# Attention, router, experts and a gated projection in one kernel: earlier weight quarters, the first h in halves, three slots' rows zeroed ahead, fewer keep-warm products

## The chip, the cores and the metric

The kernel runs on one core of one Trainium2 chip. The metric is the device time of one execution in microseconds (us), given as the median of several runs. The engines have the names of the profile: PE (TensorE, with its weight loads as PEld), DVE (VectorE), ACT (ScalarE), POOL (GpSimd) and SP (SyncE, which here only issues DMAs). Each engine works its own instructions in the order of the program, and waits on semaphores for the others.

## The reference

Three stages follow one another. Attention has batch 2, 8 heads, 768 positions and 64 columns a head; each query sees the first 8 keys and the 96 before it, with a bias that falls with distance. Its output, as 1536 rows of 512, goes to a top-1 router over 8 experts; each expert is a two-layer network with 1024 hidden columns. The third stage multiplies two projections element by element and projects back.

```python
scores = scale * np.matmul(q, k.transpose(0, 1, 3, 2))
scores = np.where(keep, scores + bias, -1000000000.0)
a = softmax(scores); attn_out = a @ v                  # (2, 8, 768, 64)
x = attn_out.transpose(0, 2, 1, 3).reshape(1536, 512)
logits = x @ w_gate;  e_idx = np.argmax(logits, axis=1)
gate_w = softmax(logits)[e_idx];  eom = sigmoid(x @ w_output_gate)
h = np.maximum(x[mask] @ w1[e], 0.0);  ye = h @ w2[e]  # for each expert e
out[mask] = gate_w[mask, None] * eom[mask, e, None] * ye
return (x @ w_a) * (x @ w_b) @ w_out
```

All inputs are float32. The kernel multiplies weights and activations as a high and a low part, so each product of the experts and of the last stage is three matmuls.

## The kernel before, in words

**Attention** runs over 12 tiles of 128 queries, two tiles to an iteration, and over pairs of heads, four steps to a tile, eight (`BODY`) to an iteration. A step's stages are spread over later steps by the lags of L295 (a software pipeline): scores of step j on PE (L661), bias and maximum on DVE (L1084), the exponential on ACT (L845), transposed probabilities (L687) and their copy (L834, or L1114 on DVE), product with the values (L718), then once a tile the transposed output (L698), the router's logits (L704) and the choice of the expert (`choose`, eight small DVE operations from L1024 to L1055). The next step's scores wait until DVE has read the last ones from PSUM (`s_scored`).

Ahead of the first scores PE multiplies a matrix of ones 24 times (`keep_warm`, L589), and 8 times behind each of the first three steps. DVE prepares the bias of the first tile (L983 to L999), then the masks for all others (L1005 to L1010), whose bias it makes between the first scores (L1014).

**Weights of expert 0.** While attention runs, POOL issues loads of `raw` in quarters (`load_quarter`, L470), at the tiles that the table `PACED` names; it issues them between the scatters of tiles (`send`, L511), which are in the same queue. ACT rounds an eighth to the high part (L858), DVE subtracts for the low part (L1152), at the steps `HIGH_AT` and `LOW_AT` of an iteration; `PARTS_BEFORE` says how many eighths are done before each iteration. ACT's first eighth of a half waits until all four quarters of it have landed (`s_raw[m]` at 64).

**From attention to the experts.** Each tile's rows are scattered to `x_sorted` in DRAM, to the region of their expert. A slot is 128 rows of one region; rows behind a region's end are zeroed (`pad_rows`), by SP for experts 0 to 3 and by POOL for 4 to 7. The table that names each slot's rows is made on DVE (L1201 to L1224) once all experts are chosen. Slot 0 closes early, and its products up (`up_half`, to 1024 columns h) fall into the last steps of attention; the rest of it follows the count of the experts (L739):

```python
            up_half(1, *first_up).then_inc(s_mm1, 1)
            ...
            transpose_h(0)
            ...
            pe.wait_ge(s_hTl, 1)
            ...
            down_part(range(6), *first_down)
            pe.wait_ge(s_sx1, 16)
            transpose_x(slot_x1)
            down_part(range(6, KF1), *first_down).then_inc(s_mm2, 1)
            slot_up(1, second)
```

Between them ACT applies the relu to all of h (L880) and rounds its transpose (L890), and DVE takes the low part (L1179). Slot 1's load is issued by SP (L383) behind two of its pads, slot 2's behind all eight. Then a loop takes slot after slot; here there are 16, and the weights of the next expert are loaded and split beside them. The last stage is three chunks of 512 rows; neither is touched by the change.

## Time and profile before

| what | value |
|---|---|
| median of 3 runs | 646.21 us (645.7 to 654.02) |
| profiled execution, its own time | 649.33 us |
| its span, first to last instruction | 647.7 us |
| PE busy | 619.1 us, 96% |
| DVE, ACT, POOL busy | 275.0, 264.9, 94.4 us |
| PE in the chain that ended last | 82% |
| mean granted clock of PE | 0.987 |

The span is some 1.6 us shorter than the execution's own time. A PEclk of 1.00 is 2.4 GHz and 0.50 is 1.2 GHz. Attention lasts to about 132 us, the slots of the experts to about 340 us, and the last stage takes the rest. A row of the timeline is merged where instructions follow closely; in brackets stands the idle time of the engine before it and what ended it.

### The profile page before, as it was taken

Reading aid. Unit: us, or ns where it says so; the run is one execution under the profiler, and the core shown is the slowest. Engines: PE = TensorE matmul, PEld = TensorE weight load, DVE = VectorE, ACT = ScalarE, POOL = GpSimd, SP = SyncE. Lnnn points to the kernel's source line nnn. Section 1 sums busy time; section 2 is a strip of 40 time slices with the busy share of each in tenths; the row PEclk is TensorE's granted clock in tenths of the full one; section 3 lists DMA queues with packets and bytes.
Section 4 is the critical chain, followed back from the end, with each engine's and each line's share of the span. In section 5 each row is a group of like instructions: output and inputs, shape, how many; then the busy total and the mean of one; then the engine's idle time right before and its main releaser. Section 6 shows DMA issues by size and latency. Waiting matters only on the chain.

```text
span 647.7 us, 10741 instructions
## 1 busy us (share of the span) xinstructions
PE 619.1 (96%) x3342; PEld 504.0 (78%) x3343; DVE 275.0 (42%) x662; ACT 264.9 (41%) x501; POOL 94.4 (15%) x190
## 2 busy tenths in 40 slices
PE   8999989978999999999899999999999999999996
PEld 7766666766788888888788888888888878888884
DVE  6688768775554554556425411130211112211110
ACT  2778667635555655657435311122211113111112
POOL 3043324531000001002203200005000002000002
PEclk9999979979999999999999999999999999999998
DMA  8778958765757657656932100004000001000001
GB/s 232 212 196 240 260 171 265 234 203 197 274 166 247 223 175 241 218 189 215 356 126 97 50 1 0 1 1 130 0 0 0 0 0 65 0 0 0 0 0 65
DMA packets 37100, 81.77 MB, mean 126 GB/s; under 512 B 3024, under 2 KB 14416, under 8 KB 36688
## 3 DMA queue, kind: packets, MB, share of 16 engines
q0 software_dynamic: 13072, 53.51, 24.1%
q1 hardware_dynamic: 24000, 27.91, 15.2%
q8 instruction: 14, 0.23, 0.2%
q14 instruction: 14, 0.11, 0.1%
HBM read 65.37 MB, written 16.04 MB: 126 GB/s over the span
## 4 chain that ended last, share of the span: by engine, by line
PE 82%; DVE 7%; DMA 5%; issue 3%; ACT 2%; POOL 1%; ACTq 0%; POOLq 0%; SPq 0%; DVEq 0%
PE wide L605 14%; PE wide L607 13%; PE wide L606 13%; PE bank L605 9%; PE bank L607 9%; PE bank L606 9%; PE bank L661 3%; DVE score L1084 2%; PE bank L687 2%; DMA slot_x<-x_sorted 2%; PE wide L589 2%; PE wide L704 2%; PE wide L639 2%; DMA raw<-wab_in 1%; PE wide L718 1%
## 5 line engine op out<-in xcount | busy, mean ns | idle before, releaser
L607 PE MATMUL wide<-ffn_xT,wbuf 128*128 128x512 f32 x288 | 112.0, 389 | 0.0
L605 PE MATMUL wide<-ffn_xT,wbuf 128*128 128x512 f32 x288 | 112.0, 389 | 0.0
L606 PE MATMUL wide<-ffn_xT,wbuf 128*128 128x512 f32 x288 | 112.0, 389 | 0.0
L1266 DVE TENSOR_TENSOR prod<-wide,a_sb 128x512 f32<-128x512 f32 x36 | 24.9, 691 | 195.4 <-ACT a_sb L944 195.4
L944 ACT ACTIVATE a_sb<-wide 128x512 f32<-128x512 f32 x36 | 21.5, 597 | 187.4 <-PE wide L607 187.4
L1166 DVE TENSOR_TENSOR wbuf<-raw,wbuf 128x2048 f32 (+1 forms) x36 | 80.9, 2288 | 33.9 <-ACT wbuf L868 33.2
L868 ACT ACTIVATE wbuf<-raw 128x2048 f32 (+1 forms) x36 | 66.9, 1907 | 16.5 <-issue 7.6
L606 PEld LDWEIGHTS wide<-ffn_xT,wbuf 128*128 128x128 f32 x288 | 54.1, 188 | 11.2
L607 PEld LDWEIGHTS wide<-ffn_xT,wbuf 128*128 128x128 f32 x288 | 54.1, 188 | 11.2
L605 PEld LDWEIGHTS wide<-ffn_xT,wbuf 128*128 128x128 f32 x288 | 54.0, 188 | 11.2
L845 ACT ACTIVATE prob<-score,negmax 128x256 f32<-128x256 f32 x96 | 47.8, 501 | 22.5 <-DVE negmax L1084 22.2
L605 PE MATMUL bank<-wbuf,slot_hT 128*128 (+1 forms) x128 | 52.6, 411 | 2.8 <-DVE slot_hT L1179 2.8
L605 PE MATMUL wide<-wbuf,slot_xT 128*128 (+1 forms) x128 | 51.4, 402 | 3.3 <-DVE slot_xT L1174 2.1
L607 PE MATMUL bank<-wbuf,slot_hT 128*128 (+1 forms) x128 | 51.0, 399 | 0.0
L606 PE MATMUL bank<-wbuf,slot_hT 128*128 (+1 forms) x128 | 50.8, 397 | 0.0
L607 PE MATMUL wide<-wbuf,slot_xT 128*128 (+1 forms) x128 | 50.1, 391 | 0.0
L606 PE MATMUL wide<-wbuf,slot_xT 128*128 (+1 forms) x128 | 49.9, 390 | 0.0
L563 POOL DMA_INDIRECT out<-out_sb,home x12 | 11.7, 974 | 260.8 <-ACT out_sb L965 257.5
L1179 DVE TENSOR_TENSOR slot_hT<-wide,slot_hT 128x1024 fp32r<-128x1024 f32 x16 | 19.6, 1224 | 59.0 <-ACT slot_hT L890 59.0
L1084 DVE CUSTOM_DVE_ANT_0 score<-bank,bias 128x256 f32<-128x256 f32 x96 | 37.2, 421 | 13.6 <-PE bank L661 11.3
L661 PE MATMUL bank<-k_sb,q_sb 64*128 64x256 f32 x192 | 34.8, 440 | 6.0 <-DVE negmax L1084 5.4
L605 PE MATMUL bank<-wbuf,prod_s 128*128 128x512 f32 x96 | 37.3, 389 | 0.0
(178 smaller groups left out, 999.7 us busy)
## 6 DMA issues: line engine op xcount, KB each, us to landing
raw<-w_in POOLq DMA_DIRECT2D x12, 2048.0 KB, 9.6
raw<-w_in POOLq DMA_DIRECT2D x16, 512.0 KB, 5.7
raw<-wab_in POOLq DMA_DIRECT2D x3, 2048.0 KB, 10.7
k_sb<-k_in SPq DMA_DIRECT2D x12, 448.0 KB, 6.3
slot_x<-x_sorted SPq DMA_DIRECT2D x17, 257.0 KB, 2.8
y_sorted<-slot_y SPq DMA_DIRECT2D x16, 257.0 KB, 6.3
y_sorted<-zeros SPq DMA_DIRECT2D x12, 257.0 KB, 5.3
q_sb<-q_in SPq DMA_DIRECT2D x12, 256.0 KB, 4.9
```

Source lines behind the costliest of these rows:

```text
L589: nc.tensor.matmul(x_ps[:, 0:P], ones[:], ones[:], start=True, stop=True)
L605: nc.tensor.matmul(out, left[0], right[0], start=first, stop=False)
L606: nc.tensor.matmul(out, left[0], right[1], start=False, stop=False)
L607: return nc.tensor.matmul(out, left[1], right[0], start=False, stop=last)
L661: last = nc.tensor.matmul(score_ps[e][:, 0:COLS], q_sb[rows, par, c, :], k_sb[rows, par, :, c, :], start=True, stop=True)
L845: nc.scalar.activation(prob[:, x, :], score[:, x, :], ACT.Exp, bias=negmax[:, x:x + 1], scale=-1.0, accum_out=rowsum[:, par, 2 * c + e:2 * ...
L868: nc.scalar.activation(dst, src if len(dst.shape) == 2 else src.unsqueeze(1), ACT.Copy).then_inc(s_hi[m], 1)
L944: nc.scalar.activation(a_sb[:], ab_ps[f % 2][0], ACT.Copy).then_inc(s_ac, 1)
L1084: nc.vector.tensor_tensor_reduce(out=score[:, x, :], in0=score_ps[e][:, 0:COLS], in1=bias[:, variant, h, :], scale=-SCALE, scalar=-3.0 * M ...
L1166: last = V.tensor_tensor(low[..., o:o + PART], src if len(hi.shape) == 2 else src.unsqueeze(1), hi, ALU.subtract)
L1179: V.tensor_tensor(slot_hT[:, 1].rearrange("p k n -> p (k n)"), hT_ps[:], slot_hT[:, 0].rearrange("p k n -> p (k n)").bitcast(F32), ALU.sub ...
L1266: V.tensor_tensor(prod[:, f % 2, :], ab_ps[f % 2][1], a_sb[:], ALU.mult).then_inc(s_g, 1)
```

## The change

It has nine parts.

- **Start.** 17 products ahead of the first scores in place of 24, and 2 behind each of the first three steps in place of 8. The router's weights `wg` are loaded behind the first tile's q, k and v, with a semaphore of their own, so that DVE waits for the two numbers alone.
- **Masks of the other tiles** go from DVE to POOL, ahead of `zeros`; the first tile's bias is made for two heads ahead of the first scores and two more behind each step's, and the others' bias two heads at a step behind steps 3 to 6.
- **Quarters.** The second half's four loads are issued at tiles 0 to 3 in place of 2 to 5, the next piece's from tile 5 on; eighths are done four to an iteration in iterations 1 to 4.
- **Rows zeroed ahead.** Six blocks of `x_sorted` (three of region 0, two of 1, one of 2) are zeroed behind the first loads, in place of one, so that slots 1 and 2 are loaded without a wait for any pad. SP's pads (3, then 0 to 2) come behind the loads of slots 1 and 2, and it waits for all eight ahead of its loop.
- **First h in halves.** Relu, transposes, high and low part of slot 0's h are done for 512 columns at a time, between other products.
- **Order behind it.** Five of the eight down products run ahead of slot 1's transposes, two behind them and one behind slot 2's. ACT does one half of its next weight conversion ahead of the first relu and the other behind the second rounding.
- **Choice.** `choose(0, ...)`, which scales the logits at one step and ranks them at the next, stands behind the scores of its step.
- **Waits** on POOL for DVE's converted numbers (`s_wide`), on DVE for the masks (`s_masks`), on PE for the halves.
- DVE's first half of the low part stands in the middle of the table's operations, the second behind them.

The first place is PE from the count of the experts (L739, then L775) to slot 1's transposes (L595, then L626); `wide` holds h and its transpose, `bank` the output of the down product. Before:

```order
L739 MATMUL bank<-chosen_sum,ones_r 128x8
L605 MATMUL wide<-wbuf,slot_xT 128x512
L606 MATMUL wide<-wbuf,slot_xT 128x512
L607 MATMUL wide<-wbuf,slot_xT 128x512
...
L639 MATMUL wide<-ident,slot_h 128x128 x8
L745 TENSOR_LOAD table
L745 ISA x2
L746 TENSOR_LOAD table
L746 ISA x2
L605 MATMUL bank<-wbuf,slot_hT 128x512
L606 MATMUL bank<-wbuf,slot_hT 128x512
L607 MATMUL bank<-wbuf,slot_hT 128x512
...
L595 MATMUL bank<-ident,slot_x_56 128x128 x4
```

Now (each "..." leaves out further products of the same three rows):

```order
L775 MATMUL bank<-chosen_sum,ones_r 128x8
L636 MATMUL wide<-wbuf,slot_xT 128x512
L637 MATMUL wide<-wbuf,slot_xT 128x512
...
L669 MATMUL wide<-ident,slot_h 128x128 x4
L636 MATMUL wide<-wbuf,slot_xT 128x512
L637 MATMUL wide<-wbuf,slot_xT 128x512
...
L669 MATMUL wide<-ident,slot_h 128x128 x4
L636 MATMUL bank<-wbuf,slot_hT 128x512
L637 MATMUL bank<-wbuf,slot_hT 128x512
L638 MATMUL bank<-wbuf,slot_hT 128x512
...
L790 TENSOR_LOAD table
...
L626 MATMUL bank<-ident,slot_x_56 128x128 x4
```

The eight transposes stand in two fours with the last up products between them, and the table is read behind five down products and no longer ahead of the first.

The second place is DVE in the first step at which logits are scaled, in the first tile of iteration 1; `ISA` on `score` is the biased score with its maximum. Before:

```order
L1024 TENSOR_TENSOR scaled<-wide,rden 128x128
L1084 ISA score,negmax<-bank,bias 128x256
L1084 ISA negmax 128x1
...
L1029 TENSOR_REDUCE logit<-scaled 128x16
L1034 TENSOR_REDUCE top<-logit 128x1
L1035 TENSOR_SCALAR pre<-logit 128x8
L1039 TENSOR_SCALAR pre<-logit,top 128x8
L1043 SCALAR_TENSOR_TENSOR cand<-pre,c_rank 128x8
L1084 ISA score,negmax<-bank,bias 128x256
```

Now:

```order
L1139 ISA score,negmax<-bank,bias 128x256
L1139 ISA negmax 128x1
L1078 TENSOR_TENSOR scaled<-wide,rden 128x128
L1083 TENSOR_REDUCE logit<-scaled 128x16
L1088 TENSOR_REDUCE top<-logit 128x1
L1089 TENSOR_SCALAR pre<-logit 128x8
L1093 TENSOR_SCALAR pre<-logit,top 128x8
L1139 ISA score,negmax<-bank,bias 128x256
...
L1097 SCALAR_TENSOR_TENSOR cand<-pre,c_rank 128x8
L1176 COPY probT<-bank 128x512
```

The scaling of the logits went from ahead of the two scores to the place between them and the reduction that reads it, and the ranking (`cand`) went behind the next step's scores.

The third place is POOL ahead of the first quarter; `tmp` holds the masks. Before:

```order
L437 AFFINE_SELECT lower<-ones 128x128
L450 MEMSET zeros 128x514
L447 IOTA c_rank 128x8
L447 IOTA c_start 128x8
L447 IOTA c_region 128x8
```

Now:

```order
L453 AFFINE_SELECT lower<-ones 128x128
L471 TENSOR_SCALAR tmp<-tmp,nums 128x32
L472 TENSOR_SCALAR tmp<-tmp 128x224
L473 TENSOR_SCALAR tmp<-tmp,nums 128x224
L475 TENSOR_TENSOR tmp<-tmp 128x224
L477 TENSOR_SCALAR tmp<-tmp,nums 128x32
L478 TENSOR_TENSOR tmp<-tmp 128x224
L480 TENSOR_SCALAR tmp<-tmp 128x256
L481 MEMSET zeros 128x514
L463 IOTA c_rank 128x8
```

Seven mask operations stand ahead of the memset of `zeros`, and with it ahead of everything that POOL issues.

```diff
--- before.py
+++ after.py
...
 CLOSED = 9
+EARLY_SLOTS = 3
...
 HALF = 4096
-WARM_UP = 24
+WARM_UP = 17
...
         HIGH_AT, LOW_AT = (1, 3, 5, 6), (2, 4, 6, 7)
-        PARTS_BEFORE = (0, 0, 3, 6, 10, 14, 16)
+        PARTS_BEFORE = (0, 0, 4, 8, 12, 16, 16)
...
             sp.dma_start(nums_i[:], nums_d).then_inc(s_small, 16)
-            sp.dma_start(wg[:], wg_d).then_inc(s_small, 16)
...
                     load_tile(b, par, par, True, b * QT + par - 2 if b else None)
+                    if b == 0 and par == 0:
+                        sp.dma_start(wg[:], wg_d).then_inc(s_gates, 16)
...
                         sp.wait_ge(s_const, 6)
-                        sp.dma_start(x_sorted[0:P, :], zeros[:]).then_inc(s_blank, 16)
+                        for e in range(EARLY_SLOTS):
+                            for i in range(EARLY_SLOTS - e):
+                                sp.dma_start(x_sorted[e * REGION + i * P:e * REGION + (i + 1) * P, :],
+                                             zeros[:]).then_inc(s_blank, 16)
...
             sp.dma_start(slot_x[:], x_sorted[0:P, :]).then_inc(s_sx, 16)
-            sp.wait_ge(s_padi, 1)
-            for e in range(E // 2):
-                pad_rows(sp, e)
...
                 sp.wait_ge(s_scat[par], 16 * (T // 2))
-            for e in range(2):
-                sp.wait_ge(s_pads[e], 16)
             sp.wait_ge(s_table, 1)
-            n = sp.value_load(table[0:1, 2 * SLOTS:2 * SLOTS + 1], min_val=E, max_val=MAX_SLOTS)
             load_slot(1, slot_x1, s_sx1)
-            for e in range(2, E):
-                sp.wait_ge(s_pads[e], 16)
...
             load_slot(2, slot_x, s_sx)
+            n = sp.value_load(table[0:1, 2 * SLOTS:2 * SLOTS + 1], min_val=E, max_val=MAX_SLOTS)
+            sp.wait_ge(s_padi, 1)
+            pad_rows(sp, EARLY_SLOTS)
+            sp.wait_ge(s_sx1, 16)
+            sp.wait_ge(s_sx, 32)
+            for e in range(EARLY_SLOTS):
+                pad_rows(sp, e)
+            for e in range(E):
+                sp.wait_ge(s_pads[e], 16)
...
+            pool.wait_ge(s_wide, 1)
...
+            rel, col = tmp[:, 0, :], tmp[:, 1, :]
+            kept, dist, less = tmp[:, 5, :], tmp[:, 6, :], tmp[:, 7, :]
...
+            G.tensor_scalar(kept, kept, -1.0, -MASKED / SCALE, ALU.add, ALU.mult).then_inc(s_masks, 1)
...
-            PACED = {2: ((1, 0),), 3: ((1, 1),), 4: ((1, 2),), 5: ((1, 3),), 6: ((2, 0),), 7: ((2, 1),),
-                     8: ((2, 2), (2, 3)), 9: ((3, 0), (3, 1)), 10: ((3, 2), (3, 3))}
+            PACED = {0: ((1, 0),), 1: ((1, 1),), 2: ((1, 2),), 3: ((1, 3),), 5: ((2, 0),), 6: ((2, 1),), 7: ((2, 2),),
+                     8: ((2, 3),), 9: ((3, 0), (3, 1)), 10: ((3, 2), (3, 3))}
...
                 if t == 0:
-                    pool.wait_ge(s_blank, 16)
+                    pool.wait_ge(s_blank, 16 * EARLY_SLOTS * (EARLY_SLOTS + 1) // 2)
...
-            def up_half(n, hi, lo):
-                for k in range(KD):
+            def up_half(n, hi, lo, ks=range(KD)):
+                for k in ks:
...
+            def transpose_first(ks):
+                for k in ks:
+                    last = nc.tensor.transpose(hT_ps[:, k * P:(k + 1) * P], slot_h[:, k * P:(k + 1) * P], ident[:])
+                return last
...
                         if first and j < 3:
-                            keep_warm(8)
+                            keep_warm(2)
...
                         if first:
-                            pe.wait_ge(s_small, 32)
+                            pe.wait_ge(s_gates, 16)
...
             pe.wait_ge(s_first_lo[0], FIRST_PARTS)
-            up_half(0, *first_up)
+            up_half(0, *first_up).then_inc(s_first_up, 1)
...
             nc.tensor.matmul(count_ps, ones_r[:], chosen_sum[:, T % 2, :], start=True, stop=True).then_inc(s_count, 1)
-            up_half(1, *first_up).then_inc(s_mm1, 1)
+            up_half(1, *first_up, range(3))
             pe.wait_ge(s_x, T)
+            pe.wait_ge(s_first_relu, 1)
+            transpose_first(range(0, KF1 // 2)).then_inc(s_first_hT, 1)
+            up_half(1, *first_up, range(3, KD)).then_inc(s_mm1, 1)
             pe.wait_ge(s_rankc, T)
-            transpose_h(0)
+            pe.wait_ge(s_relu, 1)
+            transpose_first(range(KF1 // 2, KF1)).then_inc(s_hT, 1)
+            pe.wait_ge(s_first_hTl, 1)
+            pe.wait_ge(s_first_lo[1], FIRST_PARTS)
+            down_part(range(KF1 // 2), *first_down)
+            pe.wait_ge(s_hTl, 1)
+            down_part(range(KF1 // 2, 5), *first_down)
...
             second = pe.value_load(table[0:1, 1:2], min_val=0, max_val=E - 1)
-            pe.wait_ge(s_hTl, 1)
-            pe.wait_ge(s_first_lo[1], FIRST_PARTS)
-            down_part(range(6), *first_down)
...
             transpose_x(slot_x1)
-            down_part(range(6, KF1), *first_down).then_inc(s_mm2, 1)
+            down_part(range(5, KF1 - 1), *first_down)
...
             transpose_x(slot_x)
+            down_part(range(KF1 - 1, KF1), *first_down).then_inc(s_mm2, 1)
...
-            def convert(n, m, high, size=HALF):
+            def convert(n, m, high, size=HALF, parts=(0, 1)):
...
                 act.wait_ge(s_raw[m], 16 * n + 112)
-                for o in range(0, size, PART):
+                for o in range(parts[0] * PART, min(size, (parts[-1] + 1) * PART), PART):
...
             act.sem_inc(s_ys, 16)
-            convert(1, 0, wbuf[:, 1, 0, 0, :])
-            relu(0)
-            split_h(0)
...
+            def relu_first(n):
+                return nc.scalar.activation(slot_h[:, n * 512:n * 512 + 512], h_ps[:, n * 512:n * 512 + 512], ACT.Relu)
...
+            def high_first(n):
+                return nc.scalar.activation(slot_hT[:, 0, n * 4:n * 4 + 4].rearrange("p k n -> p (k n)"),
+                                            hT_ps[:, n * 512:n * 512 + 512], ACT.Copy)
...
+            convert(1, 0, wbuf[:, 1, 0, 0, :], parts=(0,))
+            act.wait_ge(s_first_up, 1)
+            relu_first(0).then_inc(s_first_relu, 1)
+            act.wait_ge(s_first_hT, 1)
+            high_first(0).then_inc(s_first_hTh, 1)
+            act.wait_ge(s_mm1, 1)
+            relu_first(1).then_inc(s_relu, 1)
+            act.wait_ge(s_hT, 1)
+            high_first(1).then_inc(s_hTh, 1)
+            convert(1, 0, wbuf[:, 1, 0, 0, :], parts=(1,))
...
             dve.wait_ge(s_const, 2)
-            dve.wait_ge(s_small, 32)
-            then(nc.vector.tensor_copy(nums[:], nums_i[:]))
+            dve.wait_ge(s_small, 16)
+            nc.vector.tensor_copy(nums[:], nums_i[:]).then_inc(s_wide, 1)
+            dve.wait_ge(s_wide, 1)
...
             then(nc.vector.scalar_tensor_tensor(loc, glob, n_loc, loc, ALU.mult, ALU.add))
-            for h in range(H):
...
+            def bias_of_first(h):
                 slope = 2.0 ** (-8.0 * (h + 1) / H)
-                last = nc.vector.scalar_tensor_tensor(bias[:, 0, h, P:COLS], loc, -slope / SCALE, add,
-                                                      ALU.mult, ALU.add)
...
-            rel, col = tmp[:, 0, :], tmp[:, 1, :]
-            kept, dist, less = tmp[:, 5, :], tmp[:, 6, :], tmp[:, 7, :]
...
-            then(nc.vector.tensor_scalar(kept, kept, -1.0, -MASKED / SCALE, ALU.add, ALU.mult))
+                nc.vector.scalar_tensor_tensor(bias[:, 0, h, P:COLS], loc, -slope / SCALE, add, ALU.mult,
+                                               ALU.add).then_inc(s_bias0, 1)
...
+            for h in range(2):
+                bias_of_first(h)
+            kept, dist = tmp[:, 5, :], tmp[:, 6, :]
...
                     u = BODY * it + j
-                    choose(0, it, j, first, tail)
-                    if first and j == PAIRS:
-                        dve.wait_ge(s_bias, H)
+                    if first and j < PAIRS:
+                        dve.wait_ge(s_bias0, 2 * j + 2)
+                    elif first:
+                        dve.wait_ge(s_bias, 2 * (j - PAIRS) + 2)
...
                                 accum_out=negmax[:, x:x + 1]).then_inc(s_scored, 1)
-                            if first and j < PAIRS:
-                                bias_of_others(h)
+                    if first and j < PAIRS - 1:
+                        for h in (2 * j + 2, 2 * j + 3):
+                            bias_of_first(h)
+                    if first and PAIRS - 1 <= j < BODY - 1:
+                        if j == PAIRS - 1:
+                            dve.wait_ge(s_masks, MASKS)
+                        for h in (2 * (j - PAIRS) + 2, 2 * (j - PAIRS) + 3):
+                            bias_of_others(h)
+                    choose(0, it, j, first, tail)
...
+            def low_first(n):
+                return V.tensor_tensor(slot_hT[:, 1, n * 4:n * 4 + 4].rearrange("p k n -> p (k n)"),
+                                       hT_ps[:, n * 512:n * 512 + 512],
+                                       slot_hT[:, 0, n * 4:n * 4 + 4].rearrange("p k n -> p (k n)").bitcast(F32),
+                                       ALU.subtract)
...
             then(V.tensor_tensor(by_slot[1], by_slot[0], slots.unsqueeze(1).broadcast_to([P, SLOTS, E]), ALU.mult))
+            dve.wait_ge(s_first_hTh, 1)
+            low_first(0).then_inc(s_first_hTl, 1)
...
-            split_h(0)
+            dve.wait_ge(s_hTh, 1)
+            low_first(1).then_inc(s_hTl, 1)
```

## Rows read from the trace of the kernel before

**Rows 1.** timeline of the first 20 us: start us, us, engine, line, what, [idle before <-releaser]

```profile
2.69 7.06 PE L589 MATMUL wide<-ones 128*128 128x128 f32 x48 [2.69 <-POOL lower L437]
3.63 0.34 DVE L983 CAST nums<-nums_i 128x4 f32<-128x4 int32 x1 [1.48 <-DMA wg<-wg_in]
...
6.78 1.70 DVE L999 SCALAR_TENSOR_TENSOR bias<-tmp 128x128 f32<-128x128 f32 x8
9.68 0.70 PE L661 MATMUL bank<-k_sb,q_sb 64*128 64x256 f32 x4
...
15.54 2.05 PE L589 MATMUL wide<-ones 128*128 128x128 f32 x16
```

**Rows 2.** first load of the keys, issued at 2.77 us, by its line

```profile
DMA to landing us min/median/max: 4.8/4.8/4.8
```

**Rows 3.** stretches of 2 us: length, busy PE, PEld, DVE, ACT, POOL, then PEclk, DMA, GB/s

```profile
84.00:86.00 2.00, 2.00 (x13) 1.65 (x11) 0.29 (x1) 1.27 (x5) 1.74 (x2) 0.56 0.95 287
...
90.00:92.00 2.00, 2.00 (x13) 1.44 (x13) 1.18 (x6) 1.42 (x5) 0.00 (x0) 0.73 0.00 0
```

**Rows 4.** chain that ended last, whole span: start us, us, what

```profile
19.68 0.70 PE bank L661 x4
...
24.94 0.70 PE bank L661 x4
...
35.44 0.44 PE wide L698 x4
...
62.59 0.44 PE wide L698 x4
...
95.39 0.44 PE wide L698 x4
```

**Rows 5.** timeline of 74 to 84 us, where a quarter is waited for

```profile
74.10 0.79 POOL L470 DMA_DIRECT2D raw<-w_in  x1
...
80.71 0.63 ACT L858 ACTIVATE wbuf<-raw 128x512 fp32r<-128x512 f32 x1 [3.08 <-DMA raw<-w_in]
...
83.38 0.66 PE L698 MATMUL wide<-ident,oT 128*128 128x128 f32 x4 [2.74 <-ACT oT L827]
```

**Rows 6.** timeline of DVE, 96 to 100 us, two steps of an odd tile

```profile
96.91 0.29 DVE L1024 TENSOR_TENSOR scaled<-wide,rden 128x128 f32<-128x128 f32 x1 [0.92 <-PE wide L704]
97.67 0.42 DVE L1084 CUSTOM_DVE_ANT_0 score<-bank,bias 128x256 f32<-128x256 f32 x1 [0.46 <-PE bank L661]
...
99.78 0.42 DVE L1084 CUSTOM_DVE_ANT_0 score<-bank,bias 128x256 f32<-128x256 f32 x1
```

**Rows 7.** timeline of 134 to 143 us, from the last scatter to slot 1

```profile
134.41 1.10 POOL L511 DMA_INDIRECT x_sorted<-x_cur,posi  x1 [0.99 <-DVE ends_i L1200]
134.62 3.99 SPq L333 DMA_DIRECT2D x_sorted<-zeros  x4
...
135.80 1.02 ACT L880 ACTIVATE slot_h<-wide 128x1024 f32<-128x1024 f32 x1 [0.82 <-PE wide L607]
...
137.57 0.16 DVE L1224 CAST table<-few 128x1 int32<-128x1 f32 x1
...
139.13 1.22 DVE L1179 TENSOR_TENSOR slot_hT<-wide,slot_hT 128x1024 fp32r<-128x1024 f32 x1 [1.40 <-ACT slot_hT L890]
...
142.68 4.33 SPq L383 DMA_DIRECT2D slot_x<-x_sorted  x2
```

**Rows 8.** chain of waits of the stretch 126 to 170 us

```profile
147.24 0.44 PE bank L595 x4
...
149.39 0.49 PE wide L605
149.88 0.23 PE wide L606
```

**Rows 9.** landings by line: the last scatter, L511; slot 1's load, L383

```profile
DMA to landing us min/median/max: 4.9/4.9/4.9
...
DMA to landing us min/median/max: 3.3/3.3/3.3
```

27 lines of the change are left out of this document (21 added, 6 removed).

## The prediction

> **What bounds the kernel.** I read the busy shares first: PE is busy nearly throughout, every other engine less than half. So time can come only from PE, where it waits, works at the lower clock, or does work that is not needed. The 40 slices then show PE below nine tenths in the attention stage and full in the last stage, with the granted clock low in two places. The chain of waits and the timeline give the places that this change touches; from slot 2 on PE is fed without long gaps, so I take what is won before it as won at the end.
>
> 1. The start. Warm-up products hold PE until the first scores at 9.68 us [rows 1], though the keys, issued at 2.77 us, had landed by 7.6 [rows 2]. Eight more stand behind each of three steps.
> 2. Around 80 us. The quarter issued at 74.10 is used at 80.71; ACT waits 3.08 us for it, and PE stands for 2.74 us [rows 5]; then its clock is at 1.2 GHz from about 84 to 91 us [rows 3].
> 3. The first slot. Relu, transposes, rounding and subtraction run one after another from 135.80 to 140.35 us, and the eighteen down products between them and slot 1's transposes at 147.24 take 0.38 us each on average, where one at the full clock takes 0.23 [rows 7, 8].
>
> **Start.** 48 passes of the warm-up take 7.06 us, later ones 2.05 for 16 [rows 1]. Seven products are 14 passes, 1.8 us: the first scores move from 9.68 to about 7.9, where the keys are just there. DVE converts the numbers at 3.63, for which it waited on wg [rows 1]; it now starts about a microsecond earlier and prepares until 6.78 less that, plus two of the eight biases that took 1.70 us together, 0.4: ready near 6.2, so it does not bind. Steps 0 to 3 are then paced by PE and DVE handing scores to each other. That pace is (24.94 − 19.68)/3 = 1.75 us [rows 4], against 2.6 now. Step 4 comes at 7.9 + 4 × 1.75 = 14.9 in place of 19.68: 4.8 us. From this I take 0.5: the bias of the others (twice as wide as those of 1.70/8 = 0.21, so 0.8 us for two) now stands ahead of the copy of step 5, which PE waits for. **Term: 4.3.** The ends: 4.8 if that is hidden, 1.7 if the clock falls once among the sparser products (its price is below).
>
> Work moved on POOL and SP: the seven masks stand ahead of the first quarter, which is needed an iteration later, and their results are needed only behind the scores of step 3, near 14 us. The six blocks zeroed are 1.5 MB behind the loads of tile 1, and the next loads are due only at step 4; nobody waits for them before the first scatter. I cost both at nothing. If the masks took over 1.5 us each, that cover would be gone, and DVE would hold step 4.
>
> **Quarters.** The last quarter of the second half is issued two tiles sooner and wanted one tile sooner, so it lands one tile earlier against its need, 9 us, where 3.08 were missing [rows 5]. The stall goes, and with it the slow clock behind it. Three tiles take 95.39 − 62.59 = 32.8 us across the stall and 62.59 − 35.44 = 27.15 ahead of it [rows 4]. **Term: 5.6**, of which 3.1 are the wait and 2.5 the clock. What is late next is nothing here: all later loads keep their place or come sooner. The ends are 3.1, if only the wait shows in an ordinary run, and 5.6.
>
> **Choice behind the scores.** DVE scales logits in an idle gap: it waits 0.92 us for PE before it, and 0.46 after it before the scores [rows 6]. Moved behind the scores, the 0.29 us stand in a stretch where DVE works without a gap up to the next scores at 99.78 and PE waits for DVE. That costs about 0.3 in each odd tile that has an eighth in the same step (four), 0.15 in each even one (five), less 0.4 for the eighths gone from the last iteration. **Term: −1.7.** The ends are 0, if PE's own gaps take it, and −2.8.
>
> **First h in halves.** On the clock of before: the up products end at 135.8 [rows 7] plus 0.5 for the four transposes now between them; relu of the second half (half of 1.02) and four transposes end near 137.5, the first half's parts being ready by then. Relu, transposes and rounding of one half thus lie beside products of the other. Fifteen down products at 0.23 end at 141.0. Slot 1's load no longer waits for pads. The last scatter was issued at 134.41 and took 4.9 us [rows 7, 9]: 139.3, a little behind the table (137.73, now half of 1.22 later). Four pads, each with a number read ahead of its issue, were issued within 3.99 us [rows 7], so a read and an issue take 1.2 at most; I allow 0.8, an estimate: 140.1 in place of 142.68; it lands 3.3 us later [rows 9], at 143.4. From slot 1's transposes to its up products before were 149.39 − 147.24 = 2.15 us [rows 8]; so they start at 145.6 in place of 149.39. **Term: 3.8**, with the clock at 2.4 GHz. So PE still waits here, now for the load, from 141.0 to 143.4. The ends: 5.0, if without the pads beside it the scatter takes a microsecond less; 0.6, if the clock falls: some seven microseconds at half speed, 3.5, less what falls into waits.
>
> **Sum.** 4.3 + 5.6 − 1.7 + 3.8 = 12.0 us. The profiled execution took 649.33 us, so its like would take 637.3. The median of the runs is 3.1 us below it, 646.21; from there 634.2.
>
> **A rule that speaks against the cut warm-up.** When PE had stood for 2.74 us, its clock read 1.2 GHz, and full attention work went on for about seven microseconds before it read 2.4 again [rows 3, 5]. The Trainium skill, TensorE: Matmul & The Clock Gate, section "What's actually happening", says that the throttled clock is the default and that activity releases it. By that rule, on which the trace agrees, fewer products at the start and idle time before slot 1 are both exposures; it gives the second rival below.
>
> **Rivals.**
> 1. *One fall of the clock*, at the start or before slot 1. For it: 2.74 us of standing were followed by one [rows 3, 5], and the wait I expect before slot 1 is 2.4. Against it: it is shorter, and products at full rate stand on both sides. A fall costs 2.5 [rows 4] to 3.2: 634.2 + 2.9 = 637.1.
> 2. *The stall of 80 us is smaller in ordinary runs.* The profiled execution is 3.1 us above the median, about the price of one fall. Then 2.5 less is won: 636.7.
> 3. *Slot 3 waits for the pads.* SP now waits for slots 1 and 2 and for all eight pads ahead of the loop that loads slot 3. I put them at 152 to 154 us, the tag that this load waits for at about 153. It decides from there; up to 1.2 us: 635.4.
> 4. *Slower than before.* With 2 products in a step in place of 8, PE works about 1.2 of 1.75 us in the first steps (0.70 and a quarter of 2.05). If its clock falls there and attention alone does not lift it for long, each tile takes some 3 us more (an iteration at the low clock loses 6). It is against the rise near 91 us, made by attention alone [rows 3]. It decides from five tiles at the low clock, more than 12 us; with six falls or eight tiles, 658 us.
> 5. *The change does not do what it says* in one part: halves in PE's order, but the chain is still set by the load of slot 1. That is already in the sum; if slot 1's load came no earlier, 2.6 less: 636.8.
>
> **Numbers.** The forecast, all terms and no fall: 0.42, 634.2. Rival 1: 0.28. Rivals 2, 3 and 5 together: 0.22. Rival 4: 0.03. All terms at their upper ends (4.8 + 5.6 + 0 + 5.0 = 15.4, 630.8): 0.05. The lower ends (1.7 + 3.1 − 2.8 + 0.6 = 2.6) give 643.6, which needs all at once. The range 630.8 to 640.5 reaches over rivals 1 to 3 and one of them together with another, and leaves the slow end and the rare cases outside. A measurement of this kernel tells about 2% from no change, 12.9 us: 633.3. The forecast lies just above. Of its 0.42 I give 0.27 to below 633.3, with the upper ends and some of the small rivals 0.36. Within 2%: 0.60. Slower by 2%: 0.04, rival 4 and what I have not seen.
>
> **What the profile would show.** First scores near 8 us and step 4 near 15: the start. No idle row of ACT for raw, and no low clock between 70 and 90: the quarters. Three tiles at 27.2 us if the choice costs nothing, at about 27.9 with my term. The down products of slot 0 at 0.23 us each; slot 1's up products starting 3.8 us sooner against the count of the experts; a PEclk of 0.50 there means rival 1. An idle row on slot 3's load ended by the pads is rival 3. What would make me wrong: another wait for raw, a clock that falls at the start, or a last stage that does not move along with what was won.

## The result, and the profile after

The changed kernel takes 645.29 us (median of 20 runs, 639.79 to 648.67), the kernel before beside it 647.6 (20 runs). The ratio is 0.9947, interval 0.9926 to 0.9967. The ratio is made of runs taken side by side and gives 3.4 us won; the two medians differ by 2.3. Forecast were 12.0. None of the 20 runs reached the predicted 634.2. The profiled execution took 643.03 us, 6.3 less than that of before; it lies 2.3 us under its kernel's median, and that of before 1.7 over its own, so the profiles show more won than the runs.

From its page, PE's busy time, PE in 40 slices of 16 us, and the granted clock:

```profile
PE 611.5 (95%) x3292; PEld 496.5 (77%) x3293; DVE 273.5 (43%) x657; ACT 264.8 (41%) x503; POOL 98.2 (15%) x197
PE   7799999988999999999999999999999999999995
PEclk9899999999999999999999999999999999999999
```

The low clock near 80 us is gone, but one stands now in the second slice. The timeline of SP and PE shows why (start us, us, what, idle time before it and what ended it):

```profile
8.06 4.02 SPq L383 DMA_DIRECT2D x_sorted<-zeros  x6
16.16 0.41 SPq L360 DMA_DIRECT2D k_sb<-k_in  x1
24.14 0.98 PE L740 MATMUL wide<-wg,oT 128*128 128x32 f32 x8
28.86 1.23 PE L697 MATMUL bank<-k_sb,q_sb 64*128 64x256 f32 x4 [3.74 <-DMA k_sb<-k_in]
```

The keys of tile 2, issued at 16.16, land only 12.7 us later, and PE stands 3.74 us. The windows of that stretch (busy time of the engines, then clock, share of the DMA engines, GB/s):

```profile
26.00:28.00 2.00, 0.00 (x0) 0.00 (x0) 0.00 (x0) 0.00 (x0) 0.00 (x0) 1.00 1.11 298
28.00:30.00 2.00, 1.15 (x4) 0.51 (x4) 0.00 (x0) 0.00 (x0) 0.00 (x0) 0.70 1.06 349
30.00:32.00 2.00, 2.00 (x20) 1.66 (x18) 1.62 (x9) 1.09 (x4) 0.00 (x0) 0.50 0.72 227
32.00:34.00 2.00, 1.95 (x14) 1.38 (x16) 1.17 (x7) 0.63 (x2) 0.00 (x0) 0.94 0.00 1
```

All engines stand while the DMA engines are full, and when PE begins again it is at 1.2 GHz. The chain of waits gives the last product row of tiles (tile 1, 4, 7 and the last), to be read against [rows 4], where tile 1's stood at 35.44:

```profile
37.87 0.44 PE wide L734 x4
65.70 0.47 PE wide L734 x4
93.16 0.44 PE wide L734 x4
126.12 0.63 PE wide L734 x4
```

The last tile's in the kernel before:

```profile
128.40 0.63 PE wide L698 x4
```

And the way to the slots, as in [rows 7, 8]:

```profile
134.72 0.63 PE L669 MATMUL wide<-ident,slot_h 128*128 128x128 f32 x4 [0.78 <-ACT slot_h L949]
140.59 0.66 PE L626 MATMUL bank<-ident,slot_x 128*128 128x128 f32 x4 [1.80 <-DMA slot_x<-x_sorted]
143.17 0.49 PE L636 MATMUL wide<-wbuf,slot_xT 128*128 x1 [0.53 <-DVE slot_xT L1236]
158.90 0.66 PE L626 MATMUL bank<-ident,slot_x 128*128 128x128 f32 x4 [0.79 <-DMA slot_x<-x_sorted]
```

Slot 1's products start 6.2 us sooner than at 149.39 [rows 8], and slot 3's and the end 6.3 and 6.4 us sooner: what is won ahead of the slots is won at the end.

| stretch of the two profiled runs | before | after | won |
|---|---|---|---|
| scores of step 4 | 19.68 | 16.52 | 3.2 |
| from there to tile 1's output | 15.76 | 21.35 | −5.6 |
| from there to the last tile's | 92.96 | 88.25 | 4.7 |
| from there to slot 1's products | 20.99 | 17.05 | 3.9 |

The loss of 5.6 us has no term in the prediction.

### The profile page after: what moved, and what is told of

Same layout as the page of the kernel before. It is cut to its first block, busy times and chain, and to the rows that moved or that the text cites. A ratio compares the mean times of both kernels' runs of the same rounds, so it can differ in the third digit from the quotient of the medians.

```text
span 641.3 us, 10656 instructions
## 1 busy us (share of the span) xinstructions
PE 611.5 (95%) x3292; PEld 496.5 (77%) x3293; DVE 273.5 (43%) x657; ACT 264.8 (41%) x503; POOL 98.2 (15%) x197
## 4 chain that ended last, share of the span: by engine, by line
PE 77%; DVE 10%; DMA 5%; issue 4%; ACT 1%; POOL 1%; DVEq 1%; ACTq 0%; POOLq 0%; SPq 0%
PE wide L636 14%; PE wide L638 14%; PE wide L637 14%; PE bank L636 8%; PE bank L638 8%; PE bank L637 8%; DVE score L1139 3%; PE bank L697 3%; DMA k_sb<-k_in 2%; DMA raw<-wout_in 2%; PE bank L723 2%; PE wide L740 2%; DVE wbuf L1228 1%; PE wide L675 1%; DMA slot_x<-x_sorted 1%
## 5 line engine op out<-in xcount | busy, mean ns | idle before, releaser
L638 PEld LDWEIGHTS wide<-ffn_xT,wbuf 128*128 128x128 f32 x288 | 54.1, 188 | 11.1
L636 PE MATMUL bank<-wbuf,slot_hT 128*128 (+1 forms) x128 | 51.6, 403 | 0.4 <-DVE slot_hT L1241 0.4
L638 PE MATMUL bank<-wbuf,slot_hT 128*128 (+1 forms) x128 | 50.1, 392 | 0.0
L637 PE MATMUL bank<-wbuf,slot_hT 128*128 (+1 forms) x128 | 49.9, 390 | 0.0
L697 PE MATMUL bank<-k_sb,q_sb 64*128 64x256 f32 x192 | 34.4, 435 | 11.9 <-DVE negmax L1139 7.1
```

The source lines that it names most:

```text
L636: nc.tensor.matmul(out, left[0], right[0], start=first, stop=False)
L637: nc.tensor.matmul(out, left[0], right[1], start=False, stop=False)
L638: return nc.tensor.matmul(out, left[1], right[0], start=False, stop=last)
L697: last = nc.tensor.matmul(score_ps[e][:, 0:COLS], q_sb[rows, par, c, :], k_sb[rows, par, :, c, :], start=True, stop=True)
```

## Experiments on the lost 5.6 us

Six blocks zeroed are 1.5 MB, asked for from 8.06 us on; the raw quarters, 0.5 MB each, now also start in the first tiles. Three kernels move the one, the other, or both.

**Blocks late.** The six stand between the loads of tile 3's keys and values, at 24 us (the loop of SP over the first batch is written out for it):

```diff
-                    if b == 0 and par:
-                        sp.wait_ge(s_const, 6)
-                        for e in range(EARLY_SLOTS): ...
+                    load_tile(b, 2 * it + par, par, False, b * QT + 2 * it + par - 2,
+                              zero_early if it == 1 and par else None)
```

> The changed kernel, with the six blocks of x_sorted zeroed behind the loads of q and k of tile 3 (about 25 us) and not behind those of tile 1 (8 to 12 us). Theory Q (the queue): tile 2's keys, which took 12.65 us from issue to landing in the changed kernel, wait behind the 1.5 MB that are written there; at the some 330 GB/s that the queues move they cost 4 to 5 us. Then the keys land within 8 us of their issue, PE's wait of 3.74 us on them is at most 0.5, no granted clock of 0.50 is seen between 24 and 34 us, and the time is 4 to 7 us below the changed kernel: a ratio to the kernel before of 0.984 to 0.989. Rival A (asked too early): the first 30 us are full of loads anyway, and keys asked for 2.8 us sooner only wait longer; then the keys still take 11 us or more and the ratio stays at 0.993 to 0.996.

Measured: 638.59 us (636.94 to 639.59), ratio 0.9832 (0.9786 to 0.9877), 10.9 us won. In its timeline, its windows and its chain of waits:

```profile
24.85 0.70 PE L707 MATMUL bank<-k_sb,q_sb 64*128 64x256 f32 x4
```

```profile
26.00:28.00 2.00, 1.96 (x23) 1.38 (x19) 1.93 (x12) 1.15 (x5) 0.00 (x0) 1.00 1.04 204
```

```profile
120.67 0.63 PE wide L744 x4
```

The scores of tile 2 come 4.0 us sooner, with no wait and no low clock, and the last tile's output 5.45 us sooner. The keys landed 5.7 us behind their issue at 15.64. The quarters stand on POOL's queue, were not moved, and yet landed in 4.5 us (median of five) in place of 8.7. The first scatter now waits 7.0 us for the blocks, and in the other kernels with late blocks up to 8.7.

That wait isn't free. It holds POOL, whose next `denoms`, which DVE needs, comes late. In this profile DVE waits 0.80 us for it and PE loses nothing; in two of the kernels below, with late blocks too, the wait reaches PE (the timelines of e19_wait_later and e12_late_h_whole):

```profile
43.41 0.20 DVE L1214 RECIPROCAL denoms<-denoms 128x8 f32<-128x8 f32 x1 [1.72 <-POOL denoms L538]
45.37 0.70 PE L707 MATMUL bank<-k_sb,q_sb 64*128 64x256 f32 x4 [0.89 <-DVE negmax L1150]
```

```profile
47.56 0.20 DVE L1198 RECIPROCAL denoms<-denoms 128x8 f32<-128x8 f32 x1 [2.78 <-POOL denoms L538]
49.32 0.70 PE L707 MATMUL bank<-k_sb,q_sb 64*128 64x256 f32 x4 [1.36 <-DVE negmax L1135]
```

**Quarters later**, `PACED` with the second half's quarters at tiles 1, 2 and 3, the last two together; alone, and with the blocks late:

```diff
-            PACED = {0: ((1, 0),), 1: ((1, 1),), 2: ((1, 2),), 3: ((1, 3),),
+            PACED = {1: ((1, 0),), 2: ((1, 1),), 3: ((1, 2), (1, 3)),
```

> The changed kernel, with the second half's quarters issued at tiles 1, 2, 3 and 3 in place of 0, 1, 2 and 3, so that none stands in the first 25 us. Theory Q: 0.5 MB less ahead of tile 2's keys is 1.5 us; the wait on the keys goes from 3.7 to about 2.2 us, and since the clock may then stay up the time falls by 1.5 to 4 us: ratio 0.989 to 0.993. Rival A: nothing moves, 0.994 to 0.996. A wait of ACT for raw in iteration 3 would show that the two quarters at tile 3 come too late.

> The two edits together: zeros behind the loads of tile 3, quarters at tiles 1, 2, 3 and 3. Theory Q: tile 2's keys land within 7 us, no wait of PE on them, no slow clock; the start then gives the 4 us that the prediction had for it: 5 to 8 us below the changed kernel, ratio 0.982 to 0.987. Rival A: the ratio is above 0.991.

Measured: 642.07 us, 0.9884 (0.9832 to 0.9935), and 639.91, 0.9852 (0.9803 to 0.9901). With the quarters alone moved PE still waits:

```profile
27.62 1.23 PE L697 MATMUL bank<-k_sb,q_sb 64*128 64x256 f32 x4 [2.69 <-DMA k_sb<-k_in]
```

Against the 3.74 of the changed kernel that is a microsecond less; against the 5.2 to 5.9 of the three later profiles with early blocks and early quarters it is up to 3. Moved beside late blocks, they bring nothing that can be told.

**Bytes or order?** The same blocks asked for at the same time, on ACT's queue:

```diff
+            act.wait_ge(s_const, 6)
+            for e in range(EARLY_SLOTS):
+                for i in range(EARLY_SLOTS - e):
+                    act.dma_start(x_sorted[...], zeros[:]).then_inc(s_blank, 16)
```

> The changed kernel with the same six zeroed blocks asked for at the same time, but on ScalarE's queue instead of SyncE's. Theory Bytes (1.5 MB that the sixteen engines must move, whichever queue they stand on): keys of tile 2 still land about 28 us, PE waits for them 3 us or more, and the ratio to the kernel before is that of the changed kernel, 0.992 to 0.996. Rival Order (the keys stand behind the blocks on one queue): the keys land within 7 us of their issue, by 23 us, PE doesn't wait, and the ratio is that of the kernel with the blocks late, 0.983 to 0.986.

Measured: 646.07 us, 0.9948 (0.9929 to 0.9968), like the changed kernel.

```profile
30.11 1.22 PE L691 MATMUL bank<-k_sb,q_sb 64*128 64x256 f32 x4 [5.21 <-DMA k_sb<-k_in]
```

No block stood ahead of the keys on SP's queue, and they still took 14.1 us. Rival Order falls: the blocks cost what they cost on whichever queue they stand. That they do so by their number of bytes, and not because they are writes to DRAM, isn't separated from this; "the bytes" below stands for both. The Trainium skill, DMA: Bandwidth & Descriptors, section "Issuing engines are not separate DMA queues", says that transfers of all issuing engines run on the same DMA engines and interleave; this trace agrees.

**Half of them early**, three blocks at 8 us, three at 24:

> The changed kernel with three of the six blocks at their early place and three behind the keys of tile 3. Theory Bytes (what stands ahead of the keys of tile 2 is 0.77 MB less, some 2.4 us at 320 GB/s): PE waits about 1 us for the keys in place of 3.74 and its clock stays up, so most of the 5.5 us comes back: ratio 0.983 to 0.986. Rival Threshold (any blocks beside the raw quarters keep the keys late by over 2 us): ratio 0.990 or more, with a low clock near 30 us.

Measured: 638.98 us, 0.9862 (0.9836 to 0.9888). The keys landed 6.6 us behind their issue, and the scores came at 24.85, without a wait. So 0.77 MB fit, 1.5 MB do not.

**The blocks on the kernel before**, nothing else of the change:

> The kernel before with one part of the change: six zeroed blocks in place of one behind the loads of tile 1, nothing else. Theory Bytes with its point (the blocks cost only where the next keys are asked for before the blocks have left the queues): here the keys of tile 2 are asked for at 18.97 us, 2.8 us later than in the changed kernel, no quarters are moved beside the blocks, and the scores that need them come at about 26.5; so PE waits less than 1 us for them, and the ratio to the kernel before is 0.999 to 1.001. Rival (the blocks cost their time in any kernel): PE waits 2 us or more, and the ratio is 1.004 or more.

Measured: 649.72 us, 1.003 (1.0014 to 1.0046), above what was expected. At the keys theory was right: tile 2's scores came at 27.90, with no wait, against 27.85. In the profile the kernel is 1.0 us longer, and that microsecond lies at slot 3's load, which landed 8.7 us behind its issue in place of 7.5, while PE stood 2.1 us for it in place of 0.9. Whether the blocks cause that, I can't show. The measured interval also reaches the 1.004 of the rival, whose other sign, a wait of 2 us for the keys, is absent. The 5.6 us are thus a matter of what was changed together. Two things differ in the changed kernel: its faster start asks for the keys 2.8 us sooner, and a fifth quarter, at 19.25 us, is asked for before they have landed, where the kernel before asks for its fourth only at 22.4. Which of the two does how much was not run.

## Experiments on the terms of the sum

**Quarters alone** on the kernel before (`PACED` and `PARTS_BEFORE` as changed):

> The kernel before with one part of the change: the raw quarters at the changed kernel's places, nothing else. Theory (the term of 5.6 us): the wait for raw and the low clock behind it were in every run of the kernel before, so both go; the PEclk between 70 and 92 us reads 1.00, the profiled span is 5.6 us shorter, and the ratio to the kernel before is 0.991 (0.989 to 0.993). Rival A (only the wait is in an ordinary run): the ratio is 0.995. Rival B (the early quarters crowd the loads of the first tiles, as the trace of the changed kernel shows with six blocks beside them): less than 2 us is won, a ratio of 0.997 or more, and the keys of tile 2 land more than 9 us behind their issue in place of 6.9.

Measured: 644.28 us, 0.9914 (0.9885 to 0.9943): 5.6 us in ordinary runs. In its windows and its chain:

```profile
80.00:92.00 12.00, 11.56 (x106) 9.01 (x104) 9.99 (x50) 10.01 (x33) 4.59 (x13) 1.00 0.83 248
```

```profile
36.27 0.44 PE wide L698 x4
122.98 0.63 PE wide L698 x4
```

The clock stays at 2.4 GHz, and there are 86.71 us between the last two rows in place of 92.96: 6.25 in the profile. Rivals A and B fall. Its whole span, though, is only 3.3 us shorter than before's, where 5.6 were expected: its first scores came 0.84 us later, at 10.52, and its clock was low for a while near 305 us, far behind the quarters.

**The choice ahead of the scores again**, on the changed kernel and with the blocks late:

```diff
+                    choose(0, it, j, first, tail)
                     if first and j < PAIRS:
...
-                    choose(0, it, j, first, tail)
```

> The changed kernel, with the first call of the choice ahead of the scores of its step again, as before. Theory C (the scaling moved from an idle gap of DVE into its busy stretch): three tiles take 27.15 us in place of 27.3 to 27.8, and the time is 1 to 2 us below the changed kernel, ratio 0.9915 to 0.9935. Rival N (no cost): the three tiles stay and the ratio is within 0.001 of the changed kernel's 0.9947. Rival G (a gain): where PE delivers the logits late the scores wait behind the scaling, and the ratio is 0.996 or more.

> The changed kernel with the six blocks late (behind the keys of tile 3) and the choice ahead of the scores, as before. Theory C (the choice behind the scores costs 0.3 us in an odd tile and some 0.15 in an even one, 1.7 in all at most): 1 to 1.7 us less than with the blocks late alone, a ratio to the kernel before of 0.981 (0.979 to 0.983); a pair of tiles takes 18.0 to 18.1 us in place of 18.4. Rival N (its place makes no difference): 0.9832, as with the blocks late alone. Rival G (the place behind the scores is a gain): 0.985 or more.

Measured: 644.09 us, 0.9916 (0.9886 to 0.9945), and 637.81, 0.9823 (0.9797 to 0.9849). In times alone that is at the edge of what can be told, 1.2 and 0.8 us below their like. In the chain of the first, tile 1's and the last tile's output:

```profile
39.77 0.44 PE wide L734 x4
126.50 0.63 PE wide L734 x4
```

86.73 us in place of 88.25: the place behind the scores costs 1.5 us. With late blocks in both, the whole way from step 4 to the last tile is 103.05 us in place of 104.35: 1.3.

**h whole**, with the blocks late; the loads of slots 1 and 2 as changed:

```diff
-            pe.wait_ge(s_first_relu, 1)
-            transpose_first(range(0, KF1 // 2)).then_inc(s_first_hT, 1)
...
+            transpose_h(0)
...
+            down_part(range(6), *first_down)
```

> The changed kernel with the six blocks late and the first h made whole, as the kernel before does it; the loads of slots 1 and 2 still don't wait for the pads. Theory (the term of 3.8 us, and more where the wait is longer): slot 1's up products start 1 to 2.5 us later, since the whole relu, transposes and rounding stand again in front of the down products, while the load of slot 1 lands as early as with halves and is no longer what PE waits for; the ratio is 0.986 (0.985 to 0.988) against 0.9832 with the blocks late alone. Rival F (PE stands long enough for its clock to fall, as in the kernel before): PEclk reads 0.5 to 0.7 in one stretch of 124 to 140 us, 3.8 to 6 us are lost, a ratio of 0.989 to 0.992. Rival N (the load alone set the start of slot 1): no change, 0.983.

Measured: 645.99 us (9 runs, 643.28 to 651.09), 0.9928 (0.9896 to 0.996); 6.2 us more than with halves by the ratios. Its timeline:

```profile
137.06 0.79 PE L646 MATMUL bank<-wbuf,slot_hT 128*128 128x512 f32 x1 [2.38 <-DVE slot_hT L1237]
146.20 0.49 PE L646 MATMUL wide<-wbuf,slot_xT 128*128 x1 [0.32 <-DVE slot_xT L1232]
163.98 1.11 PE L636 MATMUL bank<-ident,slot_x 128*128 128x128 f32 x4 [2.86 <-DMA slot_x<-x_sorted]
```

PE stands for 2.38 us, its clock is low from 136 to 142 us and reads 0.50 up to 140, and slot 1's products come 21.2 us behind the last tile's output, against 17.07 with halves and the blocks late: 4.1 us. Rival F is right in kind. Three more losses of this run are not h's own for certain: slot 3's load landed 9.5 us behind its issue, PE stood 2.86 us and was slow again behind it; the clock was low from 12 to 20 us (below); and PE stood 1.36 us at 49.32 (above). So the 6.2 us by the ratios are more than h's share. Against the kernel before, where the same stretch took 20.99 us, the early load of slot 1 won nothing as long as h was whole. Halves without the early load were not run, so the two are shown together only.

**Keep-warm products as before** (24 and 8), with the blocks late:

> The changed kernel with the six blocks late, and the keep-warm products of the kernel before: 24 products (48 passes) ahead of the first scores and 8 in each of the first steps, in place of 17 and 2. Theory (the traces: first scores at 9.4 in both kernels, step 4 at 16.5 against 19.7): step 4 3 us later, the last tile and the end 2.6 to 3.2 us later, a ratio to the kernel before of 0.988 against 0.983. Rival P (the term of 4.3 us as predicted): 0.990. Rival K (nothing is won at the start, as the keys or DVE set it): 0.983 to 0.984.

Measured: 641.51 us, 0.9911 (0.9877 to 0.9944), the last tile's output at 124.84 in place of 120.67: 4.2 us in the profile, 5.1 by the ratios, 2.9 by the medians of runs on two chips. The 4.2 are on the high side: the 48 passes took 7.96 us in this profile, against 7.06 in that of before. The ratio lies behind both what I expected, 0.988, and rival P's 0.990; the term of the prediction, 4.3, lies among the three figures.

## Experiments on the start

With the masks on POOL, DVE's first score started behind POOL's last constant in every profiled run up to here. **13 warm-up products** in place of 17, with blocks late and the choice ahead:

> The changed kernel with the six blocks late, the choice ahead of the scores, and 13 products (26 passes) ahead of the first scores in place of 17 (34 passes). Theory (the first passes are slow until about 8 us, so eight passes fewer bring the scores as far forward as the keys allow): first scores near 8 us, the end 0.5 to 1.2 us earlier than with 17, ratio 0.981 against 0.9823. Rival G (fewer products let the granted clock fall in the first steps, as one run of the kernel with h whole showed from 12 to 20 us): 3 us or more are lost in many runs, ratio 0.986 or more, and PEclk reads 0.5 to 0.7 between 12 and 20 us.

Measured: 637.69 us, 0.9844 (0.9817 to 0.9871): nothing won. Its timeline:

```profile
7.97 0.70 PE L707 MATMUL bank<-k_sb,q_sb 64*128 64x256 f32 x4
9.80 0.29 POOL L505 CAST lower_r<-lower 128x128 fp32r<-128x128 f32 x1
10.28 0.42 DVE L1150 CUSTOM_DVE_ANT_0 score<-bank,bias 128x256 f32<-128x256 f32 x1 [3.17 <-POOL lower_r L505]
11.12 0.70 PE L707 MATMUL bank<-k_sb,q_sb 64*128 64x256 f32 x4 [1.80 <-DVE negmax L1150]
```

The first products are there at 8.7; DVE starts at 10.28, and PE stands. DVE has a wait for `s_const` at 9 (L1218 of the changed kernel) ahead of its first step. Five of the nine are made ahead of the masks; the last four, of which `lower_r` is the last, and the number tables that DVE also waits for (`s_numbers`) come behind them. A shared port was the rival: that DVE's score can't run while POOL works. **The wait moved** behind the scores of the fourth step, with 13 products and with 17:

```diff
-            dve.wait_ge(s_numbers, NUMBERS)
-            dve.wait_ge(s_const, 9)
...
                         if j == PAIRS - 1:
                             dve.wait_ge(s_masks, MASKS)
+                            dve.wait_ge(s_numbers, NUMBERS)
+                            dve.wait_ge(s_const, 9)
```

> Blocks late, choice ahead, 13 warm-up products, and VectorE's wait for GpSimd's nine constants moved from ahead of the first step to behind the scores of the fourth. Theory W (that wait, behind the seven masks that the change put ahead of the constants on GpSimd, holds VectorE's first score until 10.3 us): the first score starts within 0.6 us of the end of PE's first products, near 9.1 us, the scores of step 4 come at 15.2 in place of 16.4, and the end is 1 to 1.3 us earlier than with 13 products alone, a ratio to the kernel before of 0.980 to 0.982; no run shows a low clock between 12 and 20 us, as PE no longer stands for 1.8 us. Rival S (the two engines share a port and the score waits for GpSimd to be idle): the first score still starts 0.2 us behind the last of GpSimd's constants, near 10.3 us, and no time is won.

> The same with 17 warm-up products: blocks late, choice ahead, VectorE's wait for the constants behind the scores of the fourth step. Theory W: where the low rate of the warm-up lasts till 8 us, nothing is won (its products end at 10.0 us, as the constants do), where it ends at 6 us, 1.5; on the median 0.3 to 0.8 us less than the same kernel with the wait ahead. Rival S: no difference.

> Blocks late and choice ahead once more, beside the two with the later wait and the changed kernel on one chip: 637.8 us within 1, some 7.5 us under the changed kernel.

> The changed kernel once more on the same chip as the others: 645.3 us within 1. Theory Bytes says that it lies 5 to 8 us over the kernel with the blocks late and the choice ahead (5.5 for the keys, 0.7 to 1.1 for the choice).

Measured on one chip: 635.59 us (633.74 to 637.43), 636.98, 639.6 and 646.68; ratios 0.9795 (0.9766 to 0.9824), 0.9803 (0.9774 to 0.9832), 0.9847 (0.9815 to 0.9879) and 0.9954 (0.9933 to 0.9974). All four missed the figures expected for them: the first won a little more, its step 4 at 14.19 us and not 15.2; the second lies 2.6 us under the third and not 0.3 to 0.8; the third and the fourth are 1.8 and 1.4 us above their earlier medians, the distance between them 7.1 where 7.5 was expected. The first of them in the timeline:

```profile
7.19 0.70 PE L707 MATMUL bank<-k_sb,q_sb 64*128 64x256 f32 x4
8.09 0.42 DVE L1150 CUSTOM_DVE_ANT_0 score<-bank,bias 128x256 f32<-128x256 f32 x1 [1.03 <-PE bank L707]
```

The score follows the products at once, though POOL is busy beside it: the port falls, the wait stands. With 13 products it is 2.05% under the kernel before and 11.1 us under the changed one, and it beats both.

From the first scores to those of step 4, the two profiles with the wait moved take 7.00 us each. With the wait ahead it is 8.41 with 13 products, so there the wait costs 1.4 us; with 17 it is 7.15 in both profiles of the changed kernel, 7.47 and 7.28 in e1_zeros_late and e11_late_ahead, so there it costs 0.15 to 0.5. Another 0.8 us of the gain with 13 products is no effect of the wait: the warm-up products went faster in that profile (first scores at 7.19, not 7.97).

The repeat of blocks late and choice ahead shows in its timeline and its windows what the wait did beside its own length:

```profile
11.08 0.70 PE L707 MATMUL bank<-k_sb,q_sb 64*128 64x256 f32 x4 [1.58 <-DVE negmax L1150]
```

```profile
12.00:20.00 8.00, 7.62 (x40) 4.92 (x41) 4.21 (x21) 4.36 (x14) 1.08 (x2) 0.57 0.80 240
```

Its warm-up ended early, at 8.2 us, PE stood, and the clock was low until 20 us: 10.01 us from the first scores to step 4. So with 17 products the wait costs little where the warm-up lasts and about 3 us where it ends early. How often each comes in ordinary runs isn't known: the intervals 0.9803 and 0.9847 overlap, and the same kernel read 0.9823 on the other chip, so the 2.6 us between the medians are an effect whose size stays open.

## Why the prediction was wrong, by its own steps

- **Work costed at nothing** is the step that failed. Of the six blocks it said that "the next loads are due only at step 4; nobody waits for them before the first scatter". Nobody waits for the blocks, but the keys of tile 2, asked for behind them, wait with them: 5.6 us in the profile. Some 0.35 of it is the bias moved behind step 5, for which the start term already had 0.5 (with late blocks the stretch takes 15.95 us, before 15.60); the rest are the keys and the clock behind them. In the four profiled runs with early blocks and early quarters the keys landed 12.7, 14.3, 14.8 and 14.1 us behind their issue, so the first profile was the mildest. By the ratios, which are of different chips and good to about 3 us, blocks late bring 7.4 us of the missing 8.6. The cover named was a time at which loads are due; what was needed was the bytes in flight at that time. The keys are asked for at 16.16 us and wanted near 24.85, and with late blocks they land in 5.7, so some 3 us were free. The blocks, issued by 11.4 us, landed 7.8 to 11.9 us behind their issue, the last of them past 21.7: in flight beside the keys.
- **Masks on POOL**, in the same step. Their own results come in time, and they took 0.4 to 1.0 us each, under the 1.5 named as the limit. But they stand ahead of the last four constants and of the number tables, which DVE awaits ahead of its first step. That wait was in the program and was not looked up: what stands behind a moved piece on its own engine is late too. In the changed kernel's two profiles it costs 0.15 us; with late blocks 0.3 to 0.5 where the warm-up lasts, 1.2 to 1.4 by itself where it ends early (PE's stand of 1.58 or 1.80 less the usual 0.39), and about 3 where the clock falls behind it.
- **Start**, 4.3: step 4 came 3.2 us sooner, at 16.52 and not 14.9. First scores came at 9.4, not 7.9: the 34 passes took 6.72 us, since their slow rate lasted until about 8.4 us, in the profile of before until 5.8. The term was scaled from one run of that rate. Later passes take 0.112 us each, so seven products fewer are 1.6 us at the full rate, not 1.8.
- **Quarters**, 5.6: 6.25 in the profile, 5.6 in the runs' ratio.
- **Choice**, −1.7: −1.5 in one pair of profiles, −1.3 in the other.
- **First h in halves**, 3.8: 3.9, with the wait for the load, 1.80 us, where it was put, and the clock at 2.4 GHz. In all four profiled kernels with h whole PE stood 2.37 or 2.38 us ahead of the down products, and the clock fell to 0.50 behind it; with halves it didn't fall there.
- **Sum.** 3.2 − 5.6 + 6.25 − 1.5 + 3.9 = 6.25, and 6.2 were won up to slot 1. Without the −5.6 it would be 11.9. These are sums of one pair of profiles, the changed one with the mildest wait for keys; ordinary runs won less. In the repeat of the changed kernel the scores of tile 2 came at 31.09 and not 28.86.
- **Rivals.** The fall of the clock came, but at neither of the two places of rival 1: behind the wait for the keys. Rival 2 falls with the quarters alone. Rival 3: SP waited 3.3 us for the pads and then 0.8 for the tag, so the tag decided; PE stood 0.79 us for slot 3's load, and 0.90 before. Rival 4 did not come; its low clock in the first steps did, in the profiles of e12_late_h_whole and e11_again, for one stretch of 8 us. Rival 5: slot 1's load was issued at 137.25 in place of 142.68. Each took a price within the prediction's own terms; none was a transfer that is crowded out, and so the range, 630.8 to 640.5, ended 5 us short. The paragraph on the cut warm-up names the second rival as its outcome; it is rivals 1 and 4 that rest on it.

## What to carry to other kernels

A transfer that nobody waits for is not free: write down, for the next load that somebody needs, its issue, its need, and all bytes in flight between, on every queue. Work moved to an idle engine delays what stands behind it there, so list who waits for that, above all waits at the head of a program. Where one part makes a stretch faster and another puts bytes or work into it, cost them together: the blocks cost 1.0 us in a profile of the kernel before and 5.6 in this one, and the early quarters, without the blocks, won all that they were meant to.

## What the runs showed of the hardware

- Transfers of one queue slow those of another: with 1.5 MB of zero blocks written on SP's queue, raw quarters on POOL's landed in 8.7 us in place of 4.5, and in 9.8 with the blocks on ACT's queue.
- The first products of every run start 0.21 us apart (in passes), later ones 0.11, while the granted clock reads 1.00 throughout. The step between lay at 5.6 to 8.6 us, in different runs of the same start too; 2.6 us more at half the rate put the first scores some 1.2 us back. The Trainium skill, TensorE: Matmul & The Clock Gate, section "What's actually happening", says that this point varies from run to run. The traces agree: it lay at 8.4 and 8.6 us in the two profiles of the changed kernel, and at 8.2 and 5.8 in the two with late blocks and the choice ahead.
- PE stood 1.6 to 1.8 us near 10 us in three profiled runs; in two of them the clock read near 0.57 from 12 to 20 us, in the third it stayed at 1.00. From the first scores to tile 2's scores those two took 19.1 us, the third 16.9: behind a stand of this length a low clock took 2 us more, or there was none.

The first products in the windows of the kernel before and of the changed one. A window also counts passes that only reach into it, so its count (x11, x7) lies above the rate:

```profile
6.00:7.00 1.00, 1.00 (x11) 1.00 (x10) 0.90 (x5) 0.00 (x0) 0.00 (x0) 1.00 1.11 229
```

```profile
6.00:7.00 1.00, 1.00 (x7) 1.00 (x6) 0.97 (x2) 0.00 (x0) 0.94 (x2) 1.00 0.87 279
```
